# Preparing the second MLP's weights: lower halves on VectorE, five of eight pairs one stage earlier

## What was changed

GpSimd no longer takes part: the low parts of W2 become `w2_low` on VectorE. Pairs 0 to 4 are prepared in steps 4 to 15 of MLP1's last group, each spread over three steps; pairs 5 to 7 in rounds 0 to 5 of MLP2, behind the activation work of the round and no longer between `multiply(n, 0)` and `multiply(n, 1)`. The places, the order of the loads and two splits of the input move along. In `down2` the first four products change their order, the signal for M11 has a semaphore of its own, and in the very last round the first half of the plain product stands ahead of the sums' products. The final sums and the two stores of a block are reordered to match.

```diff
@@ -49,10 +49,8 @@
 PLACE = ((0, 0), (1, 0), (0, U), (1, U), (2, 0), (2, U))
 
 
-PLACE_OF_PAIR = (0, 1, 0, 0, 2, 1, 0, 2)
-HIGH_IN_KEPT, MIX_IN_KEPT, LOW_IN_KEPT = {5: 0, 8: 1, 12: 2}, {3: 0, 6: 1, 11: 2}, {6: 0, 9: 1, 13: 2}
-HIGH_IN_ROUND, MIX_IN_ROUND, LOW_IN_ROUND = ({n: n + 3 for n in range(5)}, {n: n + 3 for n in range(5)},
-                                             {n: n + 2 for n in range(1, 6)})
+PLACE_OF_PAIR = (0, 1, 0, 1, 0, 0, 1, 2)
+KEPT_PAIRS = 5
 
 
 def number(g, f):
@@ -195,7 +193,7 @@
         mix_done, mixhi_done, mixlo_done = sem("mix_done"), sem("mixhi_done"), sem("mixlo_done")
         h2_done, sig_done, mul_done, t_done = sem("h2_done"), sem("sig_done"), sem("mul_done"), sem("t_done")
         ghi_done, glo_done = sem("ghi_done"), sem("glo_done")
-        pt_done, pb_done, down_done = sem("pt_done"), sem("pb_done"), sem("down_done")
+        pt_done, pa_done, pb_done, down_done = sem("pt_done"), sem("pa_done"), sem("pb_done"), sem("down_done")
         x2hi_done, x2lo_done = sem("x2hi_done"), sem("x2lo_done")
         out_dve, out_act, p1_done = sem("out_dve"), sem("out_act"), sem("p1_done")
         xhi_done, xlo_done = sem("xhi_done"), sem("xlo_done")
@@ -373,10 +371,10 @@
 
                     o = out_dram[j].rearrange("(m p) n -> p m n", p=P)
                     mine = o_sb.rearrange("p (m n) -> p m n", m=KT)
+                    sp.wait_ge(out_act, j + 1)
+                    sp.dma_start(o[:, 2:3], mine[:, 2:3]).then_inc(out_sem, 16)
                     sp.wait_ge(out_dve, 5 * j + 5)
                     sp.dma_start(o[:, 0:2], mine[:, 0:2]).then_inc(out_sem, 16)
-                    sp.wait_ge(out_act, j + 1)
-                    sp.dma_start(o[:, 2:3], mine[:, 2:3]).then_inc(out_sem, 16)
 
                 def step(i, stored=None, more=True):
                     if stored is not None:
@@ -434,17 +432,17 @@
                 sp.wait_ge(w2lo_done, 2)
                 load_w2(2)
                 load_x2(1)
+                sp.wait_ge(w2lo_done, 4)
+                load_w2(3)
                 sp.wait_ge(w2lo_done, 6)
-                load_w2(3)
+                load_w2(4)
+                sp.wait_ge(w2lo_done, 10)
+                load_w2(5)
+                sp.wait_ge(lo_done, number(KEPT, NF))
+                load_w2(7)
                 store_x2(KEPT)
-                sp.wait_ge(lo_done, number(KEPT, NF))
-                load_w2(4)
                 sp.wait_ge(x2_out, 16 * GROUPS)
-                load_w2(5)
-                sp.wait_ge(w2lo_done, 8)
                 load_w2(6)
-                sp.wait_ge(w2lo_done, 10)
-                load_w2(7)
                 for j in range(WIDE):
                     if j + 2 < WIDE:
                         load_x2(j + 2)
@@ -502,11 +500,6 @@
                     load(f + TURNS)
                 with pool.Fori(1, STEPS) as i:
                     fill_gaps(i)
-                for f in range(NF):
-                    pool.wait_ge(w2hi_done, f + 1)
-                    at = 2 * f * WF
-                    pool.tensor_tensor(w_split[:, at + WF:at + 2 * WF], raw2(f // 2, f % 2, 0, WF),
-                                       w_split[:, at:at + WF].bitcast(F32), ALU.subtract).then_inc(w2lo_done, 1)
 
             @block.scalar
             def _(act):
@@ -637,7 +630,7 @@
                     if type(g) is not int or g > 0:
                         act.wait_ge(x2_out, g * 16)
                     if type(g) is int and g == KEPT:
-                        act.wait_ge(w2lo_done, 4)
+                        act.wait_ge(w2lo_done, 8)
                     act.activation(x2_sb[:, 0, :], acc(1 if type(g) is int and g == KEPT else 0, 0), ACT.Copy).then_inc(acc_act, 1)
 
                 def w1_high(f):
@@ -648,14 +641,24 @@
                     act.activation(w_split[:, 2 * f * WF:2 * f * WF + WF], w1_raw[f],
                                    ACT.Copy).then_inc(whi_done, 1)
 
-                def w2_high(p):
-
-                    act.wait_ge(mix_done, 4 * p + 4)
+                def w2_high(p, half):
+
+                    act.wait_ge(w2_in[p], 32)
                     act.wait_ge(l2_done, number(KEPT, 2 * p + 2))
-                    for half in range(2):
-                        at = 2 * (2 * p + half) * WF
-                        act.activation(w_split[:, at:at + WF], raw2(p, half, 0, WF), ACT.Copy).then_inc(w2hi_done, 1)
+                    if half == 0:
+                        act.wait_ge(mix_done, 4 * p + 4)
+                    at = 2 * (2 * p + half) * WF
+                    act.activation(w_split[:, at:at + WF], raw2(p, half, 0, WF), ACT.Copy).then_inc(w2hi_done, 1)
+
+                def mix_high(p):
                     act.activation(mixed_all(p, 0), s_raw[p % 2][:, :], ACT.Copy).then_inc(mixhi_done, 1)
+
+                def first_high(p):
+                    w2_high(p, 1)
+
+                def other_high(p):
+                    w2_high(p, 0)
+                    mix_high(p)
 
                 def whole(g, f):
                     elu(g, f)
@@ -713,18 +716,22 @@
 
                     for f in range(2, NF):
                         whole(KEPT, f)
-                        if f == 4:
+                        p = f // 2 - 2
+                        if f == 2:
                             split2(0)
-                        if f in HIGH_IN_KEPT:
-                            w2_high(HIGH_IN_KEPT[f])
+                        elif 0 <= p < KEPT_PAIRS:
+                            if f % 2 == 0:
+                                first_high(p)
+                            else:
+                                other_high(p)
 
                 def evacuate2(j):
 
-                    act.wait_ge(pb_done, ROUNDS * (j + 1))
+                    act.wait_ge(pa_done, ROUNDS * (j + 1))
                     if j > 0:
                         act.wait_ge(out_sem, 32 * j)
                     else:
-                        act.wait_ge(w2lo_done, 12)
+                        act.wait_ge(w2lo_done, 14)
                     act.activation(o_sb[:, 0:HALF], M11, ACT.Copy).then_inc(p1_done, 1)
                     act.wait_ge(down_done, ROUNDS * (j + 1))
                     act.activation(o_sb[:, 2 * N:3 * N], PLAIN, ACT.Copy).then_inc(out_act, 1)
@@ -740,9 +747,18 @@
                         t_hi(n, z)
                     if n > 0 and n % ROUNDS == 0:
                         evacuate2(n // ROUNDS - 1)
-                    if n in HIGH_IN_ROUND:
-                        w2_high(HIGH_IN_ROUND[n])
-                    if n % ROUNDS == 3 and n // ROUNDS + 1 < WIDE:
+                    if n == 0:
+                        first_high(5)
+                    elif n == 1:
+                        other_high(5)
+                    elif n == 2:
+                        first_high(6)
+                    elif n == 3:
+                        other_high(6)
+                        first_high(7)
+                    elif n == 4:
+                        other_high(7)
+                    if n % ROUNDS == 5 and n // ROUNDS + 1 < WIDE:
                         split2(n // ROUNDS + 1)
 
                 act.dma_start(ucol[:, :], ucol_dram).then_inc(ucol_in, 16)
@@ -962,11 +978,24 @@
                     dve.wait_ge(mix_done, 4 * p + 2)
                     dve.tensor_tensor(s4, raw_a(p, 0, 1), s2, ALU.subtract).then_inc(mix_done, 1)
 
-                def mix_lo(p):
+                def mix_low(p):
 
                     dve.wait_ge(mixhi_done, p + 1)
                     dve.tensor_tensor(mixed_all(p, 1), s_raw[p % 2][:, :], mixed_all(p, 0).bitcast(F32),
                                       ALU.subtract).then_inc(mixlo_done, 1)
+
+                def w2_low(p, half):
+
+                    dve.wait_ge(w2hi_done, 2 * p + 2 - half)
+                    at = 2 * (2 * p + half) * WF
+                    dve.tensor_tensor(w_split[:, at + WF:at + 2 * WF], raw2(p, half, 0, WF),
+                                      w_split[:, at:at + WF].bitcast(F32), ALU.subtract).then_inc(w2lo_done, 1)
+
+                def first_low(p):
+                    w2_low(p, 1)
+
+                def other_low(p):
+                    w2_low(p, 0)
 
                 def multiply(n, half):
 
@@ -1000,10 +1029,11 @@
                     dve.wait_ge(out_dve, 5 * j + 1)
                     dve.tensor_tensor(c12_c21.rearrange("p (o n) -> p o n", o=2), u2,
                                       psum[:, 2, :].rearrange("p (o n) -> p o n", o=2), ALU.add).then_inc(out_dve, 1)
-                    dve.tensor_tensor(c11, c11, M22, ALU.add).then_inc(out_dve, 1)
                     dve.wait_ge(out_dve, 5 * j + 2)
                     dve.tensor_tensor(c22, o_sb[:, 2 * HALF:3 * HALF], M55, ALU.add).then_inc(out_dve, 1)
-                    dve.wait_ge(out_dve, 5 * j + 4)
+                    dve.wait_ge(pb_done, ROUNDS * (j + 1))
+                    dve.tensor_tensor(c11, c11, M22, ALU.add).then_inc(out_dve, 1)
+                    dve.wait_ge(out_dve, 5 * j + 3)
```

(69 more changed lines are left out.)

## The program it belongs to

```python
def _moe_ref(x, w_in, w_out):            # MLP1
    h = x @ w_in
    g = np.where(h > 0.0, h, np.exp(np.minimum(h, 0.0)) - 1.0)
    return g @ w_out

def _moe2_ref(x, w_in, w_out):           # MLP2
    h = x @ w_in
    g = h * (1.0 / (1.0 + np.exp(-1.702 * h)))
    return g @ w_out
...
    return _moe2_ref(x=x, **moe2_kwargs) # x is MLP1's output; all float32
```

## Baseline

| what | value |
|---|---|
| median of three runs | 963.75 us (963.72 to 965.55) |
| profiled execution | 963.97 us, span of the core 961.8 us |
| TensorE matmul busy | 915.8 us, 95% |
| VectorE busy | 683.8 us, 71% |
| ScalarE busy | 524.1 us, 54% |
| GpSimd busy | 68.8 us, 7% |
| chain that ended last | TensorE 83%, VectorE 7%, ScalarE 4% |

### Its profile

The page is one execution under the profiler, slowest core; times in us unless marked ns, Lnnn a source line. Parts: engine busy times, 40 slices in busy tenths (PEclk is TensorE's granted clock), DMA queues, the critical chain, the costliest instruction groups (busy, mean ns, idle before and its releaser), DMA issues.

```text
span 961.8 us, 25375 instructions
## 1 busy us (share of the span) xinstructions
PE 915.8 (95%) x10960; PEld 836.3 (87%) x10960; DVE 683.8 (71%) x1195; ACT 524.1 (54%) x976; POOL 68.8 (7%) x82
## 2 busy tenths in 40 slices
PE   3589999999999999999999999899999999999997
PEld 3489999999999999999999977688888888888886
DVE  7878686685675866866755567977677767776765
ACT  4557746647556466475565656445445454454443
POOL 1261000000000000000001314100000000000000
PEclk9989999999999999999999999999999999999999
DMA  6553221212302112212003241100101001000000
GB/s 170 114 151 92 58 52 27 72 37 52 82 20 64 52 26 57 52 31 79 2 22 110 77 146 33 33 34 1 33 34 33 1 33 34 33 1 1 33 1 34
DMA packets 18683, 48.50 MB, mean 50 GB/s; under 512 B 2992, under 2 KB 6960, under 8 KB 18576
## 3 DMA queue, kind: packets, MB, share of 16 engines
q1 hardware_dynamic: 16480, 41.63, 15.7%
q0 software_dynamic: 1616, 4.89, 1.8%
q10 hardware_dynamic: 480, 0.40, 0.2%
HBM read 36.29 MB, written 9.44 MB: 48 GB/s over the span
## 4 chain that ended last, share of the span: by engine, by line
PE 83%; DVE 7%; ACT 4%; issue 2%; DMA 2%; SPq 0%; POOL 0%; ACTq 0%; DVEq 0%; POOLq 0%
PE psum L1489 20%; PE psum L1502 19%; PE psum L1571 18%; PE psum L1578 17%; PE psum L1262 3%; PE psum L1223 1%; PE psum L1339 1%; PE psum L1304 1%; DMA arena<-k_channels_dram 1%; DVE gate L976 1%; DMA x_raw<-x_y 1%; PE psum L1373 1%; PE psum L1365 1%; ACT w_split L657 1%; PE psum L1297 1%
## 5 line engine op out<-in xcount | busy, mean ns | idle before, releaser
L1489 PE MATMUL psum<-x_all,w_split 128*128 128x384 f32 x1152 | 227.1, 341 | 7.3 <-DVE x_all L937 5.0
L1502 PE MATMUL psum<-g_all,w_split 128*128 128x384 f32 x1152 | 224.6, 338 | 0.0
L1489 PEld LDWEIGHTS psum<-x_all,w_split 128*128 128x128 f32 x1152 | 201.4, 189 | 11.0 <-issue 7.5
L1502 PEld LDWEIGHTS psum<-g_all,w_split 128*128 128x128 f32 x1152 | 199.9, 188 | 2.3
L1041 DVE SCALAR_TENSOR_TENSOR eg<-eg,psum 128x384 f32<-128x384 f32 x128 | 71.0, 554 | 83.9 <-ACT eg L603 83.9
L633 ACT ACTIVATE g_all<-eg 128x384 fp32r<-128x384 f32 x128 | 67.1, 525 | 109.9 <-DVE eg L1041 109.7
L976 DVE TENSOR_TENSOR gate<-expo,psum 128x512 f32<-128x512 f32 x96 | 65.7, 685 | 85.2 <-ACT expo L613 85.1
L1571 PE MATMUL psum<-x_even,w_split 128*128 128x512 f32 x432 | 106.8, 399 | 4.2 <-DVE gate L976 4.0
L613 ACT ACTIVATE expo<-psum 128x512 f32<-128x512 f32 x96 | 57.1, 595 | 97.6 <-PE psum L1571 97.1
L1571 PEld LDWEIGHTS psum<-x_even,w_split 128*128 128x128 f32 x432 | 81.0, 189 | 25.7 <-DVE gate L976 6.8
L1046 DVE TENSOR_TENSOR g_all<-eg,g_all 128x384 fp32r<-128x384 f32 x128 | 72.5, 567 | 43.1 <-ACT g_all L633 42.6
(11 more groups left out here) (140 smaller groups left out, 1200.6 us busy)
## 6 DMA issues: line engine op xcount, KB each, us to landing
v_sb<-v_tokens_dram SPq DMA_DIRECT2D x8, 576.0 KB, 4.1
x_scratch<-x_y SPq DMA_DIRECT2D x8, 576.0 KB, 4.0
x<-x_scratch SPq DMA_DIRECT2D x6, 768.0 KB, 4.9
arena<-w_channels_dram SPq DMA_DIRECT2D x14, 288.0 KB, 5.4
arena<-k_channels_dram SPq DMA_DIRECT2D x14, 288.0 KB, 4.4
arena<-r_channels_dram SPq DMA_DIRECT2D x14, 288.0 KB, 4.6
w_place<-weights_dram SPq DMA_DIRECT2D x8, 384.0 KB, 3.7
out_dram<-x_y SPq DMA_DIRECT2D x6, 512.0 KB, 2.8
```

The costliest lines, as they stand in the source:

```text
L1489: mm = pe.matmul(hidden(f), w_tile(f, lo, m * P), xx, start=n == 0, stop=n == 3 * KT - 1)
L1502: mm = pe.matmul(acc(to, m), w_tile(f, lo, (KT + m) * P), gg, start=f == 0 and n == 0, stop=f == NF - 1 and n == 2)
```

## Measured

Run time went down by 1.6%.

The changed kernel takes 949.54 us (median of four runs, 946.16 to 950.05) against 963.74 us (963.40 to 965.55) before: a ratio of 0.9841, 95% interval 0.9816 to 0.9867. It is 14.2 us faster, more than forecast (956.2 us) and outside the range of 953.0 to 960.5. The profiled execution took 950.05 us, with a span of 947.9.

A forecast was written before the change was run, and what follows sets the result against it. TensorE was taken to bound the kernel, with only gaps around the handover and the tail to win: 963.75 - 7.5 (gaps) + 1 (MLP1's last group) - 1 (end) = 956.2 us, range 953.0 to 960.5 us.

The forecast's parts named there:

- the waits end on VectorE's gate, late because the preparation stands ahead of it: Around the handover to MLP2: TensorE's 7.0 us idle end on VectorE's gate, behind W2's preparation on VectorE and ScalarE.
- about 8.6 us are at stake, of which 7.5 go: TensorE, 560 to 625 us: 7.0 us idle plus 1.6 us from a lower clock; nearly all expected to go, -7.5 us.
- +1 us in the first MLP's last group: MLP1's last group: VectorE falls behind 3 to 5 us, double buffer hides some 3; +1 us net of present idle time.
- the lag of VectorE: MLP1's last group: VectorE falls behind TensorE by perhaps 3 to 5 us over ten steps.
- The loads that had to land within 6 us: MLP1's last group: these loads or VectorE cost a microsecond in each of ten steps, clock falls: 967 us; slower 0.05.
- GpSimd's subtractions slow VectorE: Overlapping VectorE operations are slow: two 512-column input splits took 4.58 us, expected about 0.7 us each beside no GpSimd.
- behind the activations both engines have 2 to 3 us free: MLP2's rounds of 8 us: VectorE and ScalarE have 2 to 3 us free, for three pairs at 3.6 us each.
- -1 us at the end: Tail: plain half in TensorE's last gap and sums begun earlier bring last sum and last store about 1 us sooner.

## Looking back

### Why the prediction was too cautious

**Main cause: in the first rounds of the second MLP, the preparation of the weights, GpSimd's holds and the splits of the next input lay in the chain that leads from one round's activations to the next, and made it longer than a TensorE round; the new schedule makes it shorter than that.** A round of TensorE is 8.09 us. In the kernel before, the first gate multiplications of successive rounds started 9.45, 11.02 and 12.17 us apart:

```profile
579.18 0.69 DVE L976 TENSOR_TENSOR gate<-expo,psum 128x512 f32<-128x512 f32 x1 [1.38 <-ACT expo L613]
579.91 1.67 DVE L1013 TENSOR_TENSOR t_raw<-gate 128x256 f32<-128x256 f32 x1
...
586.07 1.56 ACT L657 ACTIVATE w_split<-x_y 128x768 fp32r<-128x768 f32 x2
...
588.63 0.69 DVE L976 TENSOR_TENSOR gate<-expo,psum 128x512 f32<-128x512 f32 x1 [1.39 <-ACT expo L613]
...
597.41 1.66 ACT L609 ACTIVATE x_all<-x 128x512 fp32r<-128x512 f32 x3
...
599.65 0.69 DVE L976 TENSOR_TENSOR gate<-expo,psum 128x512 f32<-128x512 f32 x1 [2.94 <-ACT expo L613]
...
611.82 0.68 DVE L976 TENSOR_TENSOR gate<-expo,psum 128x512 f32<-128x512 f32 x1
```

The chain runs from the multiplication over a VectorE operation that GpSimd holds (1.67 us, 0.42 without it), the mix and a low part (1.40 us between the two multiplications of the round), the rest of the activations, and ScalarE's copies of the weights, to the sigmoid that the next multiplication needs. VectorE itself stood idle for 1.39 us of the 9.45, waiting for that sigmoid: it did not have too much work, the chain was too long. In the interval of 11.02 us the input split on ScalarE came on top (1.66 us), in that of 12.17 the one on VectorE, which GpSimd held. After the change the multiplications start 8.08 and 8.10 us apart, at TensorE's pace:

```profile
588.46 0.69 DVE L1005 TENSOR_TENSOR gate<-expo,psum 128x512 f32<-128x512 f32 x1 [0.47 <-ACT expo L606]
...
596.54 0.69 DVE L1005 TENSOR_TENSOR gate<-expo,psum 128x512 f32<-128x512 f32 x1 [0.97 <-ACT expo L606]
...
604.64 0.69 DVE L1005 TENSOR_TENSOR gate<-expo,psum 128x512 f32<-128x512 f32 x1
```

The five rounds fell from 51.52 to 40.45 us, 11.07 of the 14.2 us gained. With GpSimd's subtractions left out and nothing moved they took 45.75 us, at 8.53 us from one first multiplication to the next where no input was split: 5.8 of the 11.07 us are the subtractions and their holds, 5.3 the rest of the chain, the input splits in it included. The new schedule with the lower halves still on GpSimd has the five rounds at 40.42 us, so it takes both away, and this part does not come from the engine.

**Two pairs fewer in the rounds are what lets VectorE's own work fit; that is worked out, not run alone.** With all five pairs left in these rounds, on VectorE, behind the activations and with the mix a round ahead, VectorE's plain sum became the limit: 5.65 us of activations and 3.33 us for one pair, 8.98 us a round. That kernel took 958.07 us (962.24 before), its five rounds 46.66 us, and five of VectorE's intervals 45.4 us, 1.81 of them an input split. By these numbers, as an estimate, moving the split away would leave 43.6 us, still over the 40.45 of TensorE, and two pairs fewer, with the split left where it was, 38.7 us. The changed kernel leaves three pairs for six rounds, and VectorE is busy for 6.8 to 7.8 us of each of the five.

**The change of engine is what makes the schedule affordable, and is worth nothing without it.** In the old places, VectorE instead of GpSimd took 965.13 us against 962.30 for the kernel before, slower. In the new ones, the kernel took 949.54 us with VectorE (963.74 before) and 953.66 with GpSimd (962.30 before). The traces show where the difference lies: with GpSimd, MLP1's last group is 46.91 us long, with VectorE 42.39, and the two rounds behind it take 17.12 against 15.53 us, 6.1 us together, because each GpSimd subtraction of some 1.9 us holds one operation of VectorE. VectorE makes the same lower half in under 1.0 us.

**Step "the waits end on VectorE's gate, late because the preparation stands ahead of it": right,** as the chain above shows.

**Step "about 8.6 us are at stake, of which 7.5 go": mis-sized; 11.07 went.** The gaps of TensorE were counted as idle time, 7.0 us, plus 1.6 us for the lower clock behind one of them. The windows of the old rounds add up to 51.52 us with 44.52 busy, so 7.0 idle is right, and the clock of 0.86 over 11.99 us is 1.7. The missing 2.4 us are inside "busy": in the old round of 8.78 us the only gap named is 0.44 us, yet the round is 0.69 longer than 8.09. In a stream a matmul of `up2` starts 0.23 us after the one before and is shown for 0.40; the last one before a break is shown for its whole 0.40 us, and the first one after it for 0.51. So every break, also one too short to show as idle, counts some 0.3 us as work. Measured from start to start, the rounds show the 11 us at once. The 1.1 us of the 8.6 that were held back as unlikely to be won were won too: after the change TensorE waits for nothing there.

**Step "+1 us in the first MLP's last group": wrong in sign; it gained 1.46 us.** Two things were missed. First, the 1.16 us that TensorE stood idle there came from GpSimd's hold: the split of the next input, three operations of 512 columns, took 5.19 us beside it, where such operations take 0.68 each after the change. Without any lower-half work the group took 42.38 us, the same as with all of it on VectorE in the new places; with all of it on VectorE in the old places this break is gone too, though two small ones later leave 43.21. Second, the lag of VectorE was overrated: it was put at 3 to 5 us over ten steps. Two steps took VectorE 6.65 us against TensorE's 6.24, so the lag is 2 us in ten steps and stays inside the double buffer. The loads that had to land within 6 us did so.

**Step "GpSimd's subtractions slow VectorE": right in kind.** It was read as a general slowness; in fact one operation is held for the whole of GpSimd's. The Trainium skill, "SBUF — State Buffer", section "Who interferes with whom", says that a VectorE instruction with two SBUF inputs contends with a GpSimd instruction that reads SBUF, that the ports they share are an exclusive lock, and that the order of issue decides who blocks. The traces agree: 1.98 instead of 0.28 us for such a sum that began just after a subtraction, and 0.56 us, as ever, for a gate with only one SBUF input in the midst of one.

**Step "behind the activations both engines have 2 to 3 us free": true for VectorE (8.09 less 5.65 us), but not what made the gain.** Putting the preparation there with five pairs in the rounds took 960.11 us against 961.97 with the lower halves on VectorE, and 963.47 with GpSimd's, where the whole change gains 14: the mix and the copies that need it then stand in one round and close a ring, a chain that comes back to itself in each round, of 9.28 us. Opening it took 2.5 us more off the five rounds (49.12 to 46.66). The rest came from what the prediction treated as a detail of the price, fewer pairs in the rounds, and from the later input splits, which it did not mention.

**Step "-1 us at the end": right.** The reordering alone shortened the last stretch from 18.36 to 16.99 us, the changed kernel to 17.01. Counted from the start of the last `up2`, the last sum ends 0.7 us sooner and the last store is issued 1.1 us sooner.

The misses add up: 3.6 us in the rounds, 2.5 in MLP1's last group, 0.35 at the end, 6.4 of the 6.7 us between the forecast and the time. What stays open: how the step from 62.2 us (five pairs, mix ahead) to 56.0 us (the change) for the first seven rounds divides among the two pairs, the later input splits, and the order at the handover, where in the five-pair kernels the first pair's mix and copies still stood ahead of a sigmoid and used up the slack.

### What to carry to other kernels

Size a stall by the distance between like instructions of the bound engine, not by its idle time: breaks hide in what is shown as busy. For the engines that serve a loop, measure from one round's operation to the same one of the next. If that is longer than the round and the engine still waits in between, look for the chain through the other engine, as in the kernel before; if it never waits, its own sum is too large, and only less work per round helps. And before work is taken off GpSimd, see whether VectorE has room at that place: the move alone cost 0.3% here, and the same move after the work had been spread took 6.1 us off the stretches that it touches.

### What the runs showed of the hardware that was not expected

- A GpSimd subtraction of 768 columns (1.85 us with nothing in its way) held the VectorE operation with two inputs in SBUF that began after it until it was done: 128 columns took 1.98 us instead of 0.28, 512 columns 2.32 instead of 0.68. They ended 0.14 and 0.55 us after the subtraction. The held time is shown as VectorE's busy time, not as a wait.
- An operation of VectorE that had begun before the subtraction kept its time (0.55 us for 384 columns, begun 0.3 us before), and the subtraction took 1.96 us instead of 1.85.
- VectorE's gate, with one input in PSUM, ran through such a subtraction at 0.56 us.
- In the round of 11.99 us that had the gap of 1.82 us, the granted clock fell to its lower level, 1.2 GHz (0.50 from 577 to 579 us, a mean of 0.86 over the round); the other four slow rounds, with gaps up to 1.50 us, kept 1.00.
